# The first element's decays made on chip, and the second element's causal mask copied into the log-weight bank by ScalarE

## The diff under test

The first element's decays no longer go through DRAM: a new function `decays` on TensorE multiplies a selection matrix `sel` with `R` into a PSUM bank, and ScalarE's new `decay` takes the exponential into `eAb`. The second element's decays keep the DRAM way, in one store. The `R` operand of the first element's chunks is built by one VectorE instruction (`spread_rows`) and not by four of ScalarE's; the gates come in three parts and not four, their steps laid between the attention's steps. In the second element's steps (12 to 23) the mask is no longer a matmul: ScalarE copies it into `D_BANK`, and the gate product is accumulated on it. `kw` has two buffers. Half of the first element's first token mix (output half 1) moves behind step 12, since its bank holds the decays until then; the token weights are split in halves of a piece, and the pieces are loaded and split on another schedule. `finish` scales the attention's output in PSUM before it multiplies by the output gate.

```diff
-GATE_PARTS = [(0, CH), (CH, 2 * CH), (2 * CH, 4 * CH), (4 * CH, S)]
+GATE_PARTS = [(0, 2 * CH), (2 * CH, 4 * CH), (4 * CH, S)]
-SPLIT_AT = {1: (0,), 2: (1,), 5: (2,), 7: (3,), 9: (4,), 11: (5,), 13: (6,), 14: (7,), 15: (8,),
-            16: (9,), 17: (10, 11), 18: (12, 13), 19: (14,)}
-SPLIT_L1 = {1: 9, 3: 10, 4: 11, 6: 12, 7: 13, 9: 14}
+SP_PIECES = {2: (2,), 3: (3,), 4: (4, 5), 5: (6, 7, 8), 6: (9, 10), 7: (11, 12), 8: (13, 14)}
+GATE_AT = {1: (0,), 2: (1, 2), 3: (3, 4), 4: (5, 6), 5: (7, 8)}
+SPLIT_AT = {2: (0,), 3: (1,), 4: (2,), 5: (3,), 6: (4,), 7: (5,), 8: (6,), 9: (7,), 10: (8,), 11: (9,), 13: (10,),
+            14: (11, 12, 13), 15: (14,), 16: (15,), 17: (16, 17), 18: (18,)}
+SPLIT_L1 = {1: 14, 2: 15, 4: 16, 6: 17, 7: 18}
...
+    kw = [at("kw0", o + 27008, [P, H, 64]), at("kw1", R_S + 3328, [P, H, 64])]
+    EA_BANK = BANK[7]
...
@@ SyncE @@
             def load_scaled(cc):
-                sp.wait_ge(st_ea, 32 * (PART_OF[c] if b == 0 else 3))
+                if b == 1:
+                    sp.wait_ge(st_ea, 16)
...
                     sp.dma_start(qs[half, t], a["qT"][r, :, c, BP * b:BP * b + BP]).then_inc(ld_qs[t], 16)
+                    if b == 0:
+                        continue
                     sp.dma_start(eAb[half, t].rearrange("p a t -> p (a t)"), decay).then_inc(ld_qs[t], 16)
...
             load_qk(1)
             load_kv(1)
-            load_o(1)
+            load_scaled(1)
             load_piece(sp, 0)
             load_piece(sp, 1)
-            store_decays(1)
-            load_scaled(1)
-            load_piece(sp, 2)
-            load_piece(sp, 3)
+            load_o(1)
             for cc in range(2, NCC):
                 load_qk(cc)
-                if cc == 2:
-                    store_decays(2)
-                if cc == 4:
-                    store_decays(3)
+                if cc == NC:
+                    store_decays()
                 load_scaled(cc)
@@ TensorE @@
             def log_weights(n):
-                if n >= 1:
-                    pe.wait_ge(w_done, n)
-                pe.matmul(D_BANK, identr[:, :], mask[:, :].unsqueeze(1).to_broadcast([P, 4, P]),
-                          start=True, stop=False)
+                if n < NG // 2:
+                    if n >= 1:
+                        pe.wait_ge(w_done, n)
+                    pe.matmul(D_BANK, identr[:, :], mask[:, :].unsqueeze(1).to_broadcast([P, 4, P]),
+                              start=True, stop=False)
+                else:
+                    pe.wait_ge(mask_done, n - NG // 2 + 1)
                 pe.matmul(D_BANK, L[:, t, g], R[:, t].rearrange("p j t -> p (j t)"),
-                          start=False, stop=True).then_inc(logw_done, 1)
+                          start=False, stop=True,
+                          skip_group_check=n >= NG // 2).then_inc(logw_done, 1)
...
+            def decays(cc):
+                t = cc % 2
+                if cc == 1:
+                    pe.wait_ge(sel_ready, 1)
+                pe.wait_ge(spread_r, r_count(cc))
+                if cc >= 2:
+                    pe.wait_ge(ea_done, cc - 1)
+                for g in range(2):
+                    for r in range(2):
+                        mm = pe.matmul(EA_BANK[:, 2 * g * CH:2 * (g + 1) * CH], sel[:, g], R[:, t, r:4:2],
+                                       start=(r == 0), stop=(r == 1))
+                mm.then_inc(decay_done, 1)
...
+                if g == 0 and c < NC - 1:
+                    decays(c + 1)
                 if g == 1 and c < NC - 1:
                     to_state(c)
-                if g == 0 and c >= 2:
-                    mix_tokens(0, c - 2)
+                if g == 1 and c >= 2:
+                    mix_tokens(0, c - 2, (0,))
             step(12)
-            mix_tokens(0, NC - 2)
+            mix_tokens(0, NC - 2, (0,))
+            for c in range(2):
+                mix_tokens(0, c, (1,))
             step(13)
+            for c in range(2, NC - 1):
+                mix_tokens(0, c, (1,))
             mix_tokens(0, NC - 1)
@@ ScalarE @@
             def spread(cc):
-                for j in range(4 if cc > 0 else 0):
+                for j in range(4 if b == 1 else 0):
                     act.activation(R[0:GR, t, j], f32(AB[b][0:GR, cols]), ACT.Copy,
-                                   scale=roles[0:GR, j:j + 1]).then_inc(spread_done, 1)
+                                   scale=roles[0:GR, j:j + 1]).then_inc(spread_r, 1)
...
+            def decay(cc):
+                t = cc % 2
+                act.wait_ge(decay_done, cc)
+                if cc >= 3:
+                    act.wait_ge(qs_done, cc - 2)
+                    act.wait_ge(c_scaled, cc - 2)
+                act.activation(eAb[0:PR, t].rearrange("p a t -> p (a t)"), EA_BANK[0:PR, :],
+                               ACT.Exp).then_inc(ea_done, 1)
...
                 act.activation(W[n % 2][:, :, :].rearrange("p a b -> p (a b)"), D_BANK,
                                ACT.Exp).then_inc(w_done, 1)
+                if NG // 2 - 1 <= n < NG - 1:
+                    act.wait_ge(w_done, n + 1)
+                    act.activation(D_BANK.rearrange("p (a b) -> p a b", b=P),
+                                   f32(mask[:, :]).unsqueeze(1).to_broadcast([P, 4, P]),
+                                   ACT.Copy).then_inc(mask_done, 1)
+                if g == 0 and 1 <= cc < NC:
+                    decay(cc)
...
-                    if k == 2 and f % 2 == 1:
-                        split_hi(N_ATT + f // 2)
+                    if k == 2 and f >= 9:
+                        split_hi(N_ATT + f - 9)
...
                 if k == 2:
+                    for n in range(N_ATT + 3, N_DFT):
+                        split_hi(n)
                     folds_hi(0)
@@ VectorE @@
+            def spread_rows(cc):
+                t = cc % 2
+                dve.wait_ge(gate_step, gates_at(PART_OF[cc], 9))
+                dve.wait_ge(ah_done, PART_OF[cc] + 1)
...
+                dve.tensor_tensor(R[0:GR, t], f32(AB[0][0:GR, chunk_cols(cc)]).unsqueeze(1).to_broadcast([GR, 4, CH]),
+                                  roles[0:GR, 0:4].unsqueeze(2).to_broadcast([GR, 4, CH]),
+                                  ALU.mult).then_inc(spread_r, 1)
...
@@ GpSimd @@
-                        if cc >= 1:
-                            pool.wait_ge(state_done, state_count(cc - 1))
+                        if cc >= 2:
+                            pool.wait_ge(state_done, state_count(cc - 2))
...
+                if g == 0 and 1 <= cc < NC:
+                    scale_q(cc)
...
-                if g == 1 and c < NC - 1:
+                if g == 1 and cc >= NC and c < NC - 1:
                     scale_q(cc + 1)
-                if g == 1 and cc >= 1:
+                if g == 0 and 2 <= cc <= NC:
+                    result_lo(cc - 2)
+                if g == 1 and cc >= NC:
                     result_lo(cc - 1)
```

More of the change, by code:

```diff
@@ L75, in dft_constants @@
     return seq.astype(np.float32), chan.reshape(P, -1).astype(np.float32)
[L78 to L85, removed]
+LOADS = ([("tok1", 0, 768), ("tok1", 768, 768), ("tok2", 0, 768), ("tok2", 768, 768)]
+         + [("ch1", n * 768, 768) for n in range(6)] + [("ch2", n * 768, 768) for n in range(5)])
+L_ATT = len(LOADS)
+LOADS += [("seq", n * 640, 640) for n in range(4)] + [("chan", 0, 640), ("chan", 640, 320)]
+L_DFT = len(LOADS)
+LOADS += [("m1", n * 640, 640) for n in range(6)]
+L_M1 = len(LOADS)
+LOADS += [("m2", n * 640, 640) for n in range(5)]
+PIECES = [(name, first + half, 384, n) for n, (name, first, _) in enumerate(LOADS[:4]) for half in (0, 384)]
+N_CH1 = len(PIECES)
+PIECES += [(*load, n) for n, load in enumerate(LOADS) if n >= 4]
+N_CH2, N_ATT, N_DFT, N_M1 = [N_CH1 + n - 4 for n in (10, L_ATT, L_DFT, L_M1)]
 def build(nc, a, out):
@@ L206, in build @@
     ld_qs = [sem("ld_qs0"), sem("ld_qs1")]
-    ld_w = [sem(f"ld_w{n}") for n in range(len(PIECES))]
+    ld_w = [sem(f"ld_w{n}") for n in range(len(LOADS))]
     ld_x2 = [sem("ld_x2_0"), sem("ld_x2_1")]
@@ L273, in scaled_count, with r_count, qs_count @@
         return 4 * (cc // NC) + min(cc % NC, 4)
-    def qs_loads(cc):
-        return sum(1 for e in range(cc + 1) if e % NC and e % 2 == cc % 2)
+    def r_count(cc):
+        return cc + 1 if cc < NC else NC + 4 * (cc - NC + 1)
+    def qs_count(cc):
+        return sum((32, 64)[e // NC] for e in range(cc + 1) if e % NC and e % 2 == cc % 2)
     def piece(n):
-        name, first, cols = PIECES[n]
+        name, first, cols, _ = PIECES[n]
         hi, lo = [t[:, first:first + cols] for t in split_flat[name]]
@@ L294, in load_piece @@
     def load_piece(eng, n):
-        name, first, cols = PIECES[n]
-        eng.dma_start(piece(n)[0], a[name][:, first:first + cols]).then_inc(ld_w[n], 16)
+        name, first, cols = LOADS[n]
+        eng.dma_start(raw_flat[name][:, first:first + cols], a[name][:, first:first + cols]).then_inc(ld_w[n], 16)
     def chunk_cols(c):
@@ L351, in load_scaled, with store_decays @@
```

(79 more changed lines are left out.)

212 lines of the change are left out of this document (110 added, 102 removed).

## What the kernel has to compute

```python
# attention, per batch element and head, over t
m_new = maximum(f[t] + m, i[t]); f_stab = exp(f[t] + m - m_new); i_stab = exp(i[t] - m_new)
C = f_stab * C + i_stab * outer(v[t], k[t]);  n = f_stab * n + i_stab * k[t]
y[t] = sigmoid(o_gate[t]) * (C @ q[t]) / maximum(abs(n @ q[t]), 1)
# mixer: x is (2, 768, 320)
u = x + (relu(x^T @ w_tok1) @ w_tok2)^T;   x2 = u + relu(u @ w_ch1) @ w_ch2
# Fourier block
u = x2 + real(fft2(x2)); un = layernorm(u); out = u + relu(un @ m_ch1) @ m_ch2
```

## Baseline

| what | value |
|---|---|
| time of three runs, us: median (lowest to highest) | 420.7 (418.67 to 421.16) |
| the profiled execution's own time, us | 420.75 |
| its span, us | 418.9 |
| PE / PEld busy, us | 393.4 / 372.0 |
| DVE / ACT / POOL busy, us | 201.5 / 146.9 / 111.1 |
| matmul instructions | 2474 |
| moved by DMA | 31.25 MB |
| longest chain: PE 72%, DVE 7%, issue 7%, POOL 5%, DMA 4% | of the span |

### Profiler output for the unedited kernel

How to read it: one execution, slowest core, us unless ns; L and a number is a source line. 1 busy time by engine, 2 the same in 40 slices (tenths; PEclk the granted TensorE clock), 3 DMA queues, 4 the chain that set the end, 5 groups by cost and what they waited for, 6 DMA issues and landing times.

```text
span 418.9 us, 6332 instructions
## 1 busy us (share of the span) xinstructions
PE 393.4 (94%) x2474; PEld 372.0 (89%) x2474; DVE 201.5 (48%) x400; ACT 146.9 (35%) x317; POOL 111.1 (27%) x102
## 2 busy tenths in 40 slices
PE   8767889699998999999989999999999999999997
PEld 4556778599997999999979989999999989999997
DVE  7684555445464244214892255544953454341330
ACT  5936454535733213101552104442722300240210
POOL 5261667606644300000445000090650000000000
PEclk9995989989999999999999999999999999999999
DMA  6666475612313000005002000144040000000001
GB/s 171 206 201 207 152 219 187 198 33 90 102 34 95 17 17 0 0 17 174 31 7 104 33 1 2 55 167 167 6 127 16 2 0 18 32 2 31 17 0 49
DMA packets 18707, 31.25 MB, mean 75 GB/s; under 512 B 2629, under 2 KB 10853, under 8 KB 18677
## 3 DMA queue, kind: packets, MB, share of 16 engines
q1 hardware_dynamic: 18244, 30.71, 22.9%
q10 hardware_dynamic: 432, 0.13, 0.1%
HBM read 26.86 MB, written 3.97 MB: 74 GB/s over the span
## 4 chain that ended last, share of the span: by engine, by line
PE 72%; DVE 7%; issue 7%; POOL 5%; DMA 4%; ACT 2%; SPq 2%; POOLq 0%; DVEq 0%; ACTq 0%
PE ps L589 26%; PE ps L568 17%; PE ps L689 5%; PE ps L669 3%; PE ps L443 3%; PE ps L571 3%; PE ps L570 3%; PE ps L526 3%; POOL ch_lo L1317 2%; PE ps L467 2%; PE ps L504 2%; DMA ea_scratch<-g_ea 2%; PE ps L544 2%; DMA qz<-in_qT 2%; PE ps L452 1%
## 5 line engine op out<-in xcount | busy, mean ns | idle before, releaser
L844 ACT ACTIVATE h_hi<-ps 128x384 fp32r<-128x384 f32 x88 | 43.4, 493 | 120.1 <-PE ps L571 120.1
L1077 DVE SCALAR_TENSOR_TENSOR h_lo<-ps,h_hi 128x384 fp32r<-128x384 f32 x88 | 48.5, 554 | 56.7 <-ACT h_hi L844 56.5
L589 PE MATMUL ps<-ch_hi,h_hi 128*128 128x320 f32 x144 | 45.6, 316 | 1.7 <-POOL ch_lo L1317 1.7
L1083 DVE TENSOR_TENSOR xt<-ps,xt 128x320 f32<-128x320 f32 x24 | 11.8, 492 | 72.9 <-PE ps L589 72.9
L589 PE MATMUL ps<-ch_hi,h_lo 128*128 128x320 f32 x144 | 44.5, 309 | 0.0
L589 PE MATMUL ps<-ch_lo,h_hi 128*128 128x320 f32 x144 | 44.5, 309 | 0.0
L589 PE MATMUL ps<-m_hi,h_hi 128*128 128x320 f32 x120 | 37.5, 313 | 0.6 <-POOL m_lo L1317 0.6
L589 PE MATMUL ps<-m_hi,h_lo 128*128 128x320 f32 x120 | 37.1, 309 | 0.0
L589 PE MATMUL ps<-m_lo,h_hi 128*128 128x320 f32 x120 | 37.1, 309 | 0.0
L568 PE MATMUL ps<-uT_hi,ch_hi 128*128 128x384 f32 x96 | 33.5, 349 | 1.7 <-DVE h_lo L1077 1.7
L1317 POOL TENSOR_TENSOR m_lo<-m_raw,m_hi 128x640 fp32r<-128x640 f32 x11 | 18.1, 1668 | 60.4 <-ACT m_hi L733 60.4
(11 more groups left out here) (153 smaller groups left out, 937.8 us busy)
## 6 DMA issues: line engine op xcount, KB each, us to landing
ch_raw<-in_ch SPq DMA_DIRECT2D x11, 384.0 KB, 5.6
m_raw<-in_m SPq DMA_DIRECT2D x11, 320.0 KB, 4.7
vs<-in_vs SPq DMA_DIRECT2D x12, 168.0 KB, 2.9
kT<-in_kT SPq DMA_DIRECT2D x24, 80.0 KB
qz<-in_qT SPq DMA_DIRECT2D x24, 80.0 KB
og<-in_o SPq DMA_DIRECT2D x12, 160.0 KB, 3.7
ks<-in_ks SPq DMA_DIRECT2D x12, 160.0 KB, 3.9
x_scratch<-xt SPq DMA_DIRECT2D x12, 160.0 KB, 1.8
```

Source lines behind the costliest of these rows:

```text
L589: mm = pe.matmul(bank, h[hx][:, f, i * P:(i + 1) * P], w[wx][:, f], start=(f == 0 and hx == 0 and wx == 0), stop=(f == FCH[k] - 1 and hx = ...
L844: act.activation(h[0][:, f], h_bank(k, f), ACT.Relu).then_inc(hhi_done, 1)
L1077: dve.scalar_tensor_tensor(out=h[1][:, f], in0=h_bank(k, f), scalar=0.0, in1=f32(h[0][:, f]), op0=ALU.max, op1=ALU.subtract).then_inc(hlo_ ...
```

## On the chip

Run time went down by 5.5%.

The changed kernel takes 396.5 us (394.5 to 398.7, 4 runs), the kernel before 419.7 us (418.0 to 421.2, 4 runs): a ratio of 0.9451 with a 95% interval of 0.9376 to 0.9525, 23.2 us by the medians. The profiled execution took 398.7 us, its span is 397.0 us.

What follows compares the result with a forecast made beforehand. Up to about 84 us the prediction took waits, not TensorE, as the limit, and afterwards a nearly full TensorE. Idle time, clock, added decay matmuls and removed mask products gave 420.7 - 10 - 2 + 2.3 - 2.8 = 408.2 us, range 400 to 416.

Steps and rivals of the forecast that it cites:

- this mechanism: Front: the chain goes twice through the decays' DRAM store, 4.2 and 3.9 us, each holding back the queue behind it.
- 10 us of idle time: Front, up to about 84 us: of TensorE's 18.4 us idle, 10 us would be taken back.
- loads that could start 10 us earlier: Front: with the first element's decays out of DRAM, the loads held behind the stores could start some 10 us earlier.
- ScalarE's R copies: Front: ScalarE loses most of 10.2 us of R copies, while TensorE waited 8.3 us for its exponentials.
- The clock term: Front, where TensorE's clock is 0.88: 2 us more would be won from the clock.
- GpSimd's splits: Front: if these weight splits do not come forward with the attention, the gain is waited away; part of the 426 us case.
- The decays' 20 matmuls: First element: 20 added matmuls of about 0.115 us each would cost 2.3 us.
- The 12 mask products: Second element: 12 mask products of 0.23 us go, saving 2.8 us on a full TensorE.
- The slower ending: ScalarE's twelve mask copies delay first-layer evictions and splits come no earlier: about 426 us; slower by over 1%, chance 0.05.

## Review

### Why the prediction was wrong in size, and right in direction

The prediction said 408 us (400 to 416); 396.5 us was measured, a gain of 23.2 us where 12.5 had been summed up.

**Main cause.** The largest part of the gain that the runs show is that the first element's decays no longer go through DRAM and no longer hold the queue that loads the attention's operands. With that round trip alone put back the kernel took 410.6 us, 14.1 us more, and the first layer started at 92.7 us and not at 81.4. The prediction named this mechanism. Two more parts of the front count: with R alone built by ScalarE again 403.2 us, with the old end of a chunk alone 404.1 us. They don't add up: all three together took 413.3 us.

What the 14.1 us do not show is that the kernel before lost as much by the stores. In the variant the first store also delayed the output gate of chunk 1 (issued at 14.3 us, where the kernel before issued it at 8.3 us, ahead of its store); ScalarE waited 4.3 us for it and TensorE 3.9 us for the exponential behind it. The kernel before has other gaps: TensorE waited 8.3 us for exponentials, and ScalarE had stood 21.4 us waiting to copy the results of chunks. The changed kernel makes this copy a step later and has no such wait, but no run put that back alone, so its share is open. The variant with all three parts had the front's old length with 3 us less idle time than the kernel before and 8 us more lost to the clock; its one run at 0.978 took 405.9 us, where the kernel before took 417.3 to 420.7 us at 0.979.

**The step that failed first: 10 us of idle time and 2 us of clock in the front.** Measured in the traces, TensorE's idle time before the first layer went from 18.4 to 5.8 us, 12.6 us and not 10. The 10 us were argued by loads that could start 10 us earlier and by ScalarE's R copies as the reason of the late exponentials. The loads came forward by less: the queries issued at 28.3 us, which are chunk 3's and not chunk 2's, are issued at 22.0 us after the change, those of chunk 2 at 14.4 and not at 18.7. And with R built by ScalarE alone the wait for exponentials was 3.1 us, where it is 0.5 after the change and was 8.3 before. The clock term was too small as well: in the profiled pair the front lost 8.7 us to it before and 4.9 after, 3.8 us less and not 2. Before, TensorE's granted clock was 0.959 to 0.980 in all of 14 runs, and after it was 0.986, 0.996, 0.999 and 1.000 in the four. In stretches it stands at or near the lower of its two levels, 1.2 and not 2.4 GHz, right behind stretches in which TensorE had gaps (0.57 over 32 to 44 us of the kernel before, behind 20 to 32 us with 7.5 us of work). What it costs is seen where one kernel ran at both: the changed kernel has a span of 393.3 us at 1.000 and of 397.0 at 0.986, and the one with the mask on TensorE 394.9 us at 1.000 and 401.9 at 0.983, so 2.6 to 4.1 us for a hundredth. From 0.976 to 0.998, the medians of the runs, that is an estimate of 6 to 9 us; the gain of 23.2 us, less 12.6 of idle time and 6.9 behind the front, and with 1.4 for the products that the front gained (2.6 less 1.2), leaves about 5. With matmuls that nobody reads put into the gaps of the kernel before, the clock stayed at 1.00 through the stretches where it had been 0.57 and 0.61: the gaps are what the clock follows. That kernel took 432.1 us, since the added work cost more. By the Trainium skill, "TensorE: Matmul & The Clock Gate", section "What's actually happening", the throttled level is the default and activity releases it; the traces here agree as far as the clock fell behind gaps and came back under steady work (0.67 over 40 to 44 us and 1.00 over 44 to 48 us of the kernel before). None shows which level is the default.

**The step that was missing: the splits' schedule, 4.8 us.** In the profiled pair this is the largest miss of a single term. The prediction counted nothing for it, and took GpSimd's splits only as the way in which the gain might be lost. They gained: with only the old schedule put back the stretch behind the first layer's start was 2.0 us longer and the third block's first layer 2.8 us. The first is TensorE's wait for the channel weights' low parts (1.7 us). The second is VectorE: before, GpSimd split the sequence matrix while VectorE added the tiles of the transform, and the additions took 2.0 to 2.6 times as long (1.79 to 2.25 us a pair and not 0.88), so the low parts of the hidden layer came late. From the timeline of the kernel before (start us, us, engine, line):

```profile
202.58 2.25 DVE L1135 TENSOR_TENSOR fold<-xt 128x320 f32<-128x320 f32 x2
202.84 1.64 POOL L1317 TENSOR_TENSOR seq_lo<-seq_raw,seq_hi 128x640 fp32r<-128x640 f32 x1 [39.33 <-ACT seq_hi L733]
205.22 0.88 DVE L1135 TENSOR_TENSOR fold<-xt 128x320 f32<-128x320 f32 x2
```

The pair of additions takes 2.25 us beside a split and 0.88 us mostly without one. After the change the splits come later, and all such pairs there take 0.88 or 0.89 us.

**A term that the rows showed and that was not read: the end of a chunk.** Its last product took 1.27 us in the mean before and its successor 0.49 us. The old one reads two operands from SBUF, the new ones read one from PSUM. With the old order alone back, one product took 4.19 us next to two of GpSimd's splits, and 0.49 us where GpSimd did nothing. The Trainium skill, "SBUF — State Buffer", section "Who interferes with whom", says that a VectorE instruction with two SBUF inputs contends with a GpSimd instruction that reads SBUF; these rows agree.

**What held.** The decays' 20 matmuls were put at 2.3 us; in the chain four of them take 0.49 to 0.54 us, so about 2.6 us. The 12 mask products were put at 2.8 us: at a clock of 1.000 the kernel with them took 1.6 us more, and 1.5 us of that lie in the stretch with seven of them, where 1.6 were to be expected. For the other five, in the front, these numbers leave 0.1 us, which is less than the 0.6 us by which runs of one kernel at this clock differ. The slower ending, evictions held up by ScalarE's mask copies, did not come: TensorE waited once for such a copy, 1.6 us, in a place where loads were late as well, and from the first layer's start to the third block's second layer TensorE is busy without a gap.

**By stretches.** Predicted was 10.9 us in the front (12 for idle time and clock and 1.2 for five mask products, less 2.3 for the decays) and 1.6 behind it. The profiled executions show 15.0 and 6.9: of the 6.9 the splits are 4.8 (2.0 and 2.8), the mask 1.5, and 0.6 is open. In the front some 3 us of idle time also stay open: the three parts together give back 9.7 of 12.6. ScalarE's later copy of the results, the gates in three parts and the second `kw` buffer were not tried alone.

### What to carry to other kernels

Where TensorE has gaps, count a change that closes them twice: the gap, and the lower clock in the work behind it; take the size from the granted clock of the stretches, and compare kernels at like clocks. A store that is waited for on the queue which issues the loads delays every load behind it, so a broadcast by a small matmul can be worth far more than its own duration. A part that is put back into the new kernel meets the new kernel's order of work: look whether the waits that come back are those of the old kernel before its cost is taken for the old kernel's loss. Before a VectorE operation with two SBUF operands is put beside GpSimd's work, look in the timeline at how long it takes with and without it.

### What was not expected of the hardware

The same program ran at two clocks: the changed kernel had 0.986 in one run and 1.000 in another, and the variant with the mask on TensorE took 396.7 us at 1.000 and 407.0 us at 0.975. That variant's profiled execution kept 1.00 over a stretch of gaps at 28 to 32 us (2.61 us of work in 4) behind which the changed kernel's clock fell to 0.50, with the same 2.61 us of work there. So the gaps make the fall possible, and whether it comes differs from run to run. Put-back parts of some 3 to 4 us in their profiled executions (400.6 and 400.3 us against 397.0) thus came to 6.7 and 7.6 us by the medians, as the changed kernel's other three runs were at 0.996 and above.
